# Softmax of the first two blocks in a buffer of its own, coefficients worked out behind block 0's convolution

**Profiler page.** The page is one execution under the profiler, slowest core; times in us unless marked ns, Lnnn a source line. Parts: engine busy times, 40 slices in busy tenths (PEclk is TensorE's granted clock), DMA queues, the critical chain, the costliest instruction groups (busy, mean ns, idle before and its releaser), DMA issues.

```text
span 1452.0 us, 20462 instructions
## 1 busy us (share of the span) xinstructions
PE 1367.2 (94%) x7040; PEld 1220.0 (84%) x7040; DVE 1244.1 (86%) x1528; ACT 1070.6 (74%) x1388; POOL 457.4 (32%) x285
## 2 busy tenths in 40 slices
PE   2376999999999999999999999999999999999999
PEld 1265889888898988889898888989888898988988
DVE  5699998998989898998989899898989989888621
ACT  3577777878887787888778788877878887777521
POOL 2906242334314233431423343142334314200000
PEclk9688999999999999999999999999999999999999
DMA  8200001000000100000010000001000000000000
GB/s 242 68 2 0 31 1 42 1 31 11 30 11 0 41 0 30 11 30 11 0 41 0 30 11 30 11 0 41 0 30 11 30 11 0 12 0 1 12 12 11
DMA packets 12658, 32.30 MB, mean 22 GB/s; under 512 B 1620, under 2 KB 7378, under 8 KB 12624
## 3 DMA queue, kind: packets, MB, share of 16 engines
q1 hardware_dynamic: 11888, 31.73, 6.7%
q10 hardware_dynamic: 736, 0.12, 0.0%
HBM read 25.55 MB, written 6.29 MB: 22 GB/s over the span
## 4 chain that ended last, share of the span: by engine, by line
PE 76%; DVE 12%; ACT 7%; issue 4%; POOL 1%; DMA 0%; ACTq 0%; DVEq 0%
PE dn L663 32%; PE bank L654 9%; PE bank L655 8%; PE bank L656 8%; PE bank L657 8%; PE bank L658 8%; DVE den L589 4%; ACT seed L471 2%; PE bank L670 2%; DVE num L581 2%; DVE num L578 1%; DVE num L594 1%; ACT L471 1%; DVE num L600 1%; ACT seed L477 1%
## 5 line engine op out<-in xcount | busy, mean ns | idle before, releaser
L663 PE MATMUL dn<-dn_w,num 128*128 128x192 f32 x2048 | 379.3, 330 | 15.9 <-DVE num L600 8.7
L663 PEld LDWEIGHTS dn<-dn_w,num 128*128 128x128 f32 x2048 | 344.1, 192 | 23.3 <-DVE num L600 8.4
L456 ACT ACTIVATE den<-bank,coef 128x512 f32<-128x512 f32 x256 | 175.5, 686 | 177.5 <-PE bank L658 158.7
L663 PE MATMUL dn<-dn_w,glu 128*128 128x192 f32 x1536 | 280.9, 327 | 5.3 <-DVE glu L625 5.3
L663 PEld LDWEIGHTS dn<-dn_w,glu 128*128 128x128 f32 x1536 | 254.3, 190 | 13.2 <-DVE glu L625 9.1
L578 DVE TENSOR_TENSOR num<-num,bank 128x512 f32<-128x512 f32 x256 | 173.9, 679 | 65.2 <-ACT num L458 63.3
L594 DVE SCALAR_TENSOR_TENSOR num<-num,coef,seed 128x1024 f32<-128x1024 f32 x128 | 182.5, 1427 | 40.1 <-ACT seed L477 39.6
L458 ACT ACTIVATE num<-bank,coef 128x512 f32<-128x512 f32 x256 | 199.7, 780 | 0.0
L600 DVE SCALAR_TENSOR_TENSOR num<-den,num 128x1024 f32<-128x1024 f32 x128 | 191.9, 1500 | 0.0
L579 DVE SCALAR_TENSOR_TENSOR den<-den,coef,bank 128x512 f32<-128x512 f32 x256 | 189.0, 738 | 0.0
L581 DVE SCALAR_TENSOR_TENSOR num<-num,coef,bank 128x512 f32<-128x512 f32 x256 | 189.0, 738 | 0.0
(11 more groups left out here) (81 smaller groups left out, 1970.3 us busy)
## 6 DMA issues: line engine op xcount, KB each, us to landing
x_in<-in_x_dram SPq DMA_DIRECT2D x14, 960.0 KB
out_dram<-y_out SPq DMA_DIRECT2D x16, 384.0 KB, 2.3
w_blk<-in_weight_gen_dram SPq DMA_DIRECT2D x15, 112.0 KB, 2.0
dn_w<-in_moe_w_out_dram SPq DMA_DIRECT2D x1, 1536.0 KB, 20.0
dn_w<-in_moe_w_out_dram SPq DMA_DIRECT2D x1, 1152.0 KB, 9.9
num<-in_moe_w_in_dram SPq DMA_DIRECT2D x1, 768.0 KB, 6.1
num<-in_moe_w_in_dram SPq DMA_DIRECT2D x2, 384.0 KB, 7.9
seed<-in_moe_w_gate_dram SPq DMA_DIRECT2D x1, 768.0 KB, 9.6
```

The lines of the kernel that those rows point to most:

```text
L663: done = pe.matmul(banks[:, j // 2, j % 2 * D:(j % 2 + 1) * D], acts[:, j * P:(j + 1) * P], w, start=first and j % 2 == 0, stop=last, skip ...
```

**Old kernel.**

| what | value |
|---|---|
| median of 3 runs | 1454.21 us (1453.73 to 1454.92) |
| profiled execution, its own time | 1453.84 us |
| its span in the trace | 1452.0 us |
| TensorE (PE) busy | 1367.2 us, 94% |
| VectorE (DVE) busy | 1244.1 us, 86% |
| ScalarE (ACT) busy | 1070.6 us, 74% |
| GpSimd (POOL) busy | 457.4 us, 32% |
| chain that ended last | PE 76%, DVE 12%, ACT 7%, issue 4%, POOL 1% |
| PE busy, first three of 40 slices (36.3 us each) | 20%, 30%, 70% |
| PE busy, slices behind them | 60%, then 90% or more |

**Task.**

```python
def _attn_ref(x, weight_gen):                 # x [2, 4096, 192], weight_gen [2, 4096, 8, 7]
    w = weight_gen - np.max(weight_gen, axis=-1, keepdims=True)
    w = np.exp(w)
    w = w / (np.sum(w, axis=-1, keepdims=True) + 1e-09)
    # out[s] = sum over k of w[s, :, k] * x_pad[s + k], head by head (8 heads of 24)

def _moe_ref(x, w_in, w_out, a, b):           # w_in [192, 2048]
    h = x @ w_in
    P = a[0] + a[1] * h + a[2] * h * h + a[3] * h * h * h
    Q = 1.0 + np.abs(b[0]) * np.abs(h) + np.abs(b[1]) * h * h
    return (P / (Q + 1e-06)) @ w_out

def _moe2_ref(x, w_gate, w_val, w_out, rms_g):  # w_gate, w_val [192, 1536]
    xn = x / np.sqrt(np.mean(x * x, axis=-1, keepdims=True) + 1e-06) * rms_g
    g = xn @ w_gate
    return (g / (1 + np.exp(-g)) * (xn @ w_val)) @ w_out
```

**Change tried.** Block 0's softmax now works on a buffer `w_first` that holds the logits of blocks 0 and 1, so that one set of operations does both; the lists' softmax entries start at block 2 and `w_blk` is loaded with block 2's logits first. Block 1's convolution reads its taps from `w_first`. The three operations on the coefficients stand behind block 0's convolution and the first two remainders.

```diff
@@ -92,7 +92,8 @@
 STORE_LAG = 2
 
 ONCE = ("piece",)
-FROM_BLOCK_1 = ("peak", "less", "exp", "inverse", "norm", "mul", "add", "xpose", "x_high", "x_low")
+FROM_BLOCK = {"peak": 2, "less": 2, "exp": 2, "inverse": 2, "norm": 2,
+              "mul": 1, "add": 1, "xpose": 1, "x_high": 1, "x_low": 1}
 LAG = {(name, n): lag for name, n, lag in PE_PROGRAM}
 
 
@@ -105,7 +106,7 @@
             if name in ONCE:
                 there = isinstance(i, int) and i == lag
             elif isinstance(i, int):
-                there = (1 if name in FROM_BLOCK_1 else 0) <= i - lag <= last
+                there = FROM_BLOCK.get(name, 0) <= i - lag <= last
             else:
                 there = True
             if there:
@@ -168,13 +169,13 @@
         stage = sb("stage", [P, 2, F2])
 
         x_in = sb("x_in", [P, XW])
-        w_blk = sb("w_blk", [P, SLOTS * HK])
+        w_blk, w_first = sb("w_blk", [P, SLOTS * HK]), sb("w_first", [P, 2 * SLOTS * HK])
         conv = sb("conv", [P, SLOTS, D + DB])
         prod = sb("prod", [P, 2, ROW])
         xn_t = sb("xn_t", [P, SLOTS, D + DB])
         y_out = sb("y_out", [P, SLOTS, D])
         square = sb("square", [P, SLOTS, D])
-        peaks, totals = sb("peaks", [P, SLOTS * H]), sb("totals", [P, SLOTS * H])
+        peaks, totals = sb("peaks", [P, 2 * SLOTS * H]), sb("totals", [P, 2 * SLOTS * H])
 
         ident = sb("ident", [P, P])
         coef = sb("coef", [P, 16])
@@ -192,6 +193,7 @@
         dn2 = ctx.enter_context(nc.psum_tensor("dn2", [P, 2, T], F32))
 
         small_in = sem("small_in")
+        wgen_first = sem("wgen_first")
         wgen_in = sem("wgen_in")
         piece_in = [sem(f"piece_in{n}") for n in range(8)]
         down_in = [sem(f"down_in{n}") for n in range(2)]
@@ -266,8 +268,10 @@
         def chunk(ring, n, width=1):
             return ring[:, n * T:(n + width) * T]
 
-        def taps_of(k):
-            return w_blk[:, :].rearrange("p (a k) -> p a k", k=K)[:, :, k:k + 1]\
+        def taps_of(k, blk):
+
+            early = isinstance(blk, int) and blk < 2
+            return (w_first[:, blk * SLOTS * HK:(blk + 1) * SLOTS * HK] if early else w_blk[:, :]).rearrange("p (a k) -> p a k", k=K)[:, :, k:k + 1]\
                 .broadcast_to([P, SLOTS * H, D // H])
 
         def rows_of(k):
@@ -290,18 +294,25 @@
             return blk * 16 + 80 if not isinstance(blk, int) or blk else 48
 
 
-        logits = w_blk[:, :].rearrange("p (a k) -> p a k", k=K)
-
-        def over_taps(groups):
-            return groups[:, :].unsqueeze(2).broadcast_to([P, SLOTS * H, K])
+        def soft(blk):
+            taps, groups = (w_first, 2 * SLOTS * H) if isinstance(blk, int) and blk == 0 else (w_blk, SLOTS * H)
+            return taps[:, :].rearrange("p (a k) -> p a k", k=K), peaks[:, 0:groups], totals[:, 0:groups]
+
+        def soft_count(blk):
+            return blk if not isinstance(blk, int) or blk else 1
+
+        def over_taps(groups, taps):
+            return groups.unsqueeze(2).broadcast_to(list(taps.shape))
 
         def less_peak(eng, blk):
-            wait(eng, sm_peak, blk + 1)
-            eng.tensor_tensor(logits, logits, over_taps(peaks), ALU.subtract).then_inc(sm_less, 1)
+            taps, peak, _ = soft(blk)
+            wait(eng, sm_peak, soft_count(blk))
+            eng.tensor_tensor(taps, taps, over_taps(peak, taps), ALU.subtract).then_inc(sm_less, 1)
 
         def normalise(eng, blk):
-            wait(eng, sm_inverse, blk + 1)
-            eng.tensor_tensor(logits, logits, over_taps(totals), ALU.mult).then_inc(sm_norm, 1)
+            taps, _, total = soft(blk)
+            wait(eng, sm_inverse, soft_count(blk))
+            eng.tensor_tensor(taps, taps, over_taps(total, taps), ALU.mult).then_inc(sm_norm, 1)
 
         block = ctx.enter_context(nc.Block())
 
@@ -331,15 +342,16 @@
             sp.dma_start(dst[:, :, :], src).then_inc(down_in[0], 16)
             sp.wait_ge(conv0_ready, 1)
             load_first(1)
-            sp.dma_start(w_blk[:, :], w_rows[:, SLOTS * HK:2 * SLOTS * HK]).then_inc(wgen_in, 16)
+            sp.dma_start(w_blk[:, :], w_rows[:, 2 * SLOTS * HK:3 * SLOTS * HK]).then_inc(wgen_in, 16)
             src, dst = DOWN[1]
             sp.dma_start(dst[:, :, :], src).then_inc(down_in[1], 16)
 
             def load(i):
 
                 sp.wait_ge(tap_ready, i * K + K)
-                sp.dma_start(w_blk[:, :], w_rows[:, bass.ds(i * SLOTS * HK + 2 * SLOTS * HK, SLOTS * HK)])\
-                  .then_inc(wgen_in, 16)
+                if not isinstance(i, int) or i > 0:
+                    sp.dma_start(w_blk[:, :], w_rows[:, bass.ds(i * SLOTS * HK + 2 * SLOTS * HK, SLOTS * HK)])\
+                      .then_inc(wgen_in, 16)
                 sp.dma_start(x_in[:, :], x_rows[:, bass.ds(i * ROW + (2 * SLOTS - HALO) * D, XW)])\
                   .then_inc(x_in_ready, 16)
 
@@ -386,13 +398,13 @@
             def tap_product(blk, k):
                 if k == 0:
                     wait(pool, x_in_ready, x_count(blk))
-                    wait(pool, sm_norm, blk + 1)
+                    wait(pool, sm_norm, soft_count(blk))
                     wait(pool, xt_ready, blk * 2)
-                    pool.tensor_tensor(conv_heads, slot_heads(rows_of(0)), slot_heads(taps_of(0)), ALU.mult)                        .then_inc(tap_ready, 1)
+                    pool.tensor_tensor(conv_heads, slot_heads(rows_of(0)), slot_heads(taps_of(0, blk)), ALU.mult)                        .then_inc(tap_ready, 1)
                 else:
                     if k >= 3:
                         wait(pool, tap_sum, (blk - 1) * (K - 2) + k - 2)
-                    pool.tensor_tensor(by_head(prod[:, k % 2, :]), rows_of(k), taps_of(k), ALU.mult)\
+                    pool.tensor_tensor(by_head(prod[:, k % 2, :]), rows_of(k), taps_of(k, blk), ALU.mult)\
                         .then_inc(tap_ready, 1)
 
             def tap_add(blk, k):
@@ -420,7 +432,7 @@
 
         @block.scalar
         def _(act):
-            act.dma_start(w_blk[:, :], w_rows[:, 0:SLOTS * HK]).then_inc(wgen_in, 16)
+            act.dma_start(w_first[:, :], w_rows[:, 0:2 * SLOTS * HK]).then_inc(wgen_first, 16)
             act.dma_start(A_RAW, a.partition_broadcast(P)).then_inc(small_in, 16)
             act.dma_start(B_RAW, b.partition_broadcast(P)).then_inc(small_in, 16)
             g_col = rms_g.rearrange("(d o) -> d o", o=1)
@@ -429,8 +441,9 @@
                 act.dma_start(coef[half * DB:(half + 1) * DB, 13:14], g_col[DA:D, :]).then_inc(small_in, 16)
 
             def exponentials(blk, _):
-                wait(act, sm_less, blk + 1)
-                act.activation(w_blk[:, :], w_blk[:, :], ACT.Exp).then_inc(sm_exp, 1)
+                taps, _, _ = soft(blk)
+                wait(act, sm_less, soft_count(blk))
+                act.activation(taps, taps, ACT.Exp).then_inc(sm_exp, 1)
 
             def piece_high(_, n):
                 act.wait_ge(piece_in[n], 16 * len(PIECES[n][0]))
@@ -510,16 +523,21 @@
         @block.vector
         def _(dve):
             def softmax_peak(blk, _):
-                wait(dve, wgen_in, blk * 16 + 16)
-                dve.tensor_reduce(peaks[:, :], logits, axis=AX_X, op=ALU.max).then_inc(sm_peak, 1)
+                taps, peak, _ = soft(blk)
+                if isinstance(blk, int) and blk == 0:
+                    dve.wait_ge(wgen_first, 16)
+                else:
+                    wait(dve, wgen_in, blk * 16 - 16)
+                dve.tensor_reduce(peak, taps, axis=AX_X, op=ALU.max).then_inc(sm_peak, 1)
 
             def softmax_inverse(blk, _):
-                wait(dve, sm_exp, blk + 1)
-                dve.tensor_reduce(totals[:, :], logits, axis=AX_X, op=ALU.add).then_inc(sm_total, 1)
-                wait(dve, sm_total, blk + 1)
-                dve.tensor_scalar(peaks[:, :], totals[:, :], 1e-9, None, ALU.add).then_inc(sm_guard, 1)
-                wait(dve, sm_guard, blk + 1)
-                dve.reciprocal(totals[:, :], peaks[:, :]).then_inc(sm_inverse, 1)
+                taps, guarded, total = soft(blk)
+                wait(dve, sm_exp, soft_count(blk))
+                dve.tensor_reduce(total, taps, axis=AX_X, op=ALU.add).then_inc(sm_total, 1)
+                wait(dve, sm_total, soft_count(blk))
+                dve.tensor_scalar(guarded, total, 1e-9, None, ALU.add).then_inc(sm_guard, 1)
+                wait(dve, sm_guard, soft_count(blk))
+                dve.reciprocal(total, guarded).then_inc(sm_inverse, 1)
 
             def piece_low(n):
                 dve.wait_ge(whi, n + 1)
@@ -528,24 +546,18 @@
             dve.memset(coef[:, 14:15], EPS_Q)
             softmax_peak(0, 0)
             less_peak(dve, 0)
-            dve.wait_ge(small_in, 16 * 5)
-            dve.tensor_scalar(A_NEG, A_RAW, -1.0, None, ALU.mult)
-            dve.tensor_scalar(B_ABS, B_RAW, -1.0, None, ALU.mult).then_inc(coefs, 1)
-            dve.wait_ge(coefs, 1)
-            dve.tensor_tensor(B_ABS, B_ABS, B_RAW, ALU.max).then_inc(coefs, 1)
```

(11 more changed lines are left out.)

**Estimate beforehand.** The head was taken to be bound by order, not throughput: 12.6 us saved less 0.3 for a later transfer, 1454.2 - 12.3 = 1441.9. Predicted 1441.8 us, 1439.6 to 1444.6 in 8 of 10 cases.

**Outcome.** New time over old: 0.9935, so faster.

The changed kernel took 1444.99 us (median of 4 runs, 1444.48 to 1445.34) beside 1454.34 us for the kernel before (4 runs, 1453.73 to 1454.92): a ratio of 0.9935, 95% interval 0.9918 to 0.9953. It is 9.35 us faster, where 12.4 us had been forecast, and lies 0.4 us above the range.

A forecast was written before the change was run, and what follows sets the result against it.

The forecast's parts named there:

- The cause of the gain: Head of the program: block 0's first linear pass on ScalarE stands behind block 1's exponential, which waits for GpSimd's subtraction at 44.45.
- The size of the start: Without that exponential, the linear pass follows ScalarE's last weight piece at 32.78, about 12.6 us earlier; Horner moves to about 34.2.
- a later transfer: The doubled first transfer at the start may delay the weight pieces by 0.3 us, taken off the 12.6 saved.
- The small part: Block 0's convolution starts about 1 us earlier without the wait for small coefficients, but gains nothing behind the transfer-bound last weight piece.
- The step that failed: Block 0 behind the first Horner step, a chain between VectorE, ScalarE and TensorE, should move as a whole, about 12.6 us.
- its slack of some 6 us: GpSimd beside VectorE: block 1's transposes move to about 80, convolution ended at 73.56; rival with GpSimd slowed gives 1457, slower 0.02.
- the blocks go on at the old pace: Behind the head, later blocks keep their pace, so the 12.3 us saved stay to the end: 1441.9 us.

**Why the prediction had the gain right and its size wrong.**

The forecast was 1441.8 us, within 1439.6 to 1444.6; the kernel took 1444.99.

**The cause of the gain was right.** The kernel went from 1454.34 to 1444.99 us because block 0's first linear pass on ScalarE no longer stands behind block 1's exponential, which waited for four weight remainders on GpSimd. That pass moved from 45.36 to 33.30, 12.06 us. With a single wait put back, so that the pass came at 42.91, and all the rest of the change left in, the kernel took 1452.63 us.

**The size of the start was right.** 12.6 us less 0.3 for a later transfer had been forecast, 12.06 came. ScalarE's last weight piece came at 31.91 and not 31.29, 0.62 later, twice what I allowed. That the doubled first transfer delays it isn't shown: in a second trace of the changed kernel it came at 30.55. Moving the last two pieces behind the linear passes put the first pass at 28.25 and so showed that the transfer is what binds it.

**The small part was right.** Block 0's convolution started at 9.16 instead of 10.68, where 1 us had been forecast, and this gained nothing that the runs can tell: with the coefficients put back in their old place the changed kernel took 1445.40 us (1443.38 to 1446.53). In the kernel before, the same move alone was worth 1.7 us (1452.84), because there the chain ran through GpSimd's remainders and not through a transfer.

**The step that failed** was that the work behind, in block 0, moves as a whole: the sum had no term for what VectorE newly loses to GpSimd. VectorE's first Horner step (the first step of the rational activation) moved by 12.06 us, and GpSimd's convolution of block 1 by 4.2 us (47.26 to 43.06), as it still waits for its remainders. So the two came to lie over each other in another way. A VectorE step of 128x1024 with both tensors in SBUF waits until the GpSimd operation under way has ended. The first six such steps took 15.3 us instead of 12.0, and of the 12.06 us 2.69 were gone at 66.76, at the step behind the six. Less these 2.69, the measured time would be 1442.3 us, an estimate, and within the range. With most of block 1's convolution left out the six took 7.3 us and the kernel 1440.15 us. With three of the remainders moved into VectorE's idle time, so that the convolution began at 38.73, nothing left out, they took 13.8 us, 1.2 us of the lead went instead of 2.69, and the kernel took 1443.04 us. The intervals of this ratio (0.9906 to 0.9934) and of the changed kernel's (0.9918 to 0.9953) overlap, so it is the trace that ties it to the cause. A second trace of the changed kernel lost the same, 2.5 us (a lead of 13.42 and then 10.88).

I had seen the contention, but from one side only: I counted GpSimd's product of 2.41 instead of 1.54 us as GpSimd's loss and asked whether its slack of some 6 us would hold. It held: the convolution ended at 71.31 and its transposes came at 84.55, 13 us later. The rows of the kernel before had the other side too: VectorE steps of 2.82 us, where the same step took 1.2 to 1.3 us with GpSimd idle.

The Trainium skill, page "SBUF — State Buffer", section "SBUF: two separate sides", has this as a rule: a VectorE operation with two SBUF inputs and a GpSimd operation that reads SBUF need one pair of ports, the one that starts first has it for its whole instruction, and the other "fully blocks". The traces agree: with the remainders of GpSimd started early, a VectorE operation on two columns took 3.37 us instead of 0.16, and Horner steps, which read one operand from PSUM, kept their 0.67 to 0.74 us beside remainders of GpSimd.

**That the blocks go on at the old pace was right, but for one stretch that isn't the change's.** A further 1 us (lead 9.35 to 8.36) went between 147 and 196 in the first trace, where TensorE ran at its lower level (0.63 us a matmul instead of 0.39) from 151.0 to 154.8. In the second trace of the same kernel that stretch ran at the higher level after the same idle time of 2.30 us, and the loss was absent. Seven of the twelve traces have it, that of the kernel before with only the coefficients moved among them (1.0 us there too), and the trace of the kernel before hasn't. So it is a matter of the single execution, and comparing two single traces puts 1 us too much or too little on a change. The kernel before itself seems to have both: 21 executions of it, timed together, fell into 10 from 1453.59 to 1454.00 us and 11 from 1454.51 to 1455.07, with none between. No run forced the stretch, and its share in the medians isn't known.

**The range was too narrow**, by 0.4 us, and the missing term of 2.69 us alone is more than that. It also took no account of the scatter. The first linear pass now takes over that of the transfers: the last piece came at 31.91 and at 30.55 in two traces of one kernel, and at 33.46 in a third with the coefficients in their old place. The second set of the changed kernel spread over 1442.89 to 1446.96 us, 4.1 us, where the kernel before, timed alongside, kept within 2.2 us (1453.58 to 1455.73). That the transfer is the cause of this wider spread is argued and not shown: the kernel before with the coefficients alone moved doesn't start behind that transfer, and its 11 times spread over 3.1 us.

**What to carry to other kernels.**

When a change lets one engine start earlier, list which engines do not move with it, and read every pair of VectorE and GpSimd operations that will newly overlap: in these traces a VectorE operation with two SBUF operands waited for the rest of GpSimd's current operation (2.82 us instead of 1.2), and one that reads PSUM took no longer (0.67 to 0.74 us). Put GpSimd's long operations beside VectorE's PSUM work, or give the short ones to VectorE where it idles. When a freed start becomes bound by a transfer, widen the range by the scatter of the transfer, here 1.36 us between two traces of one kernel. And a difference of 1 us between two single traces is put down to the change only when further executions show it too.

**What the runs showed of the hardware.**

- The wait of VectorE goes by GpSimd's operation, not by VectorE's: 3.37 us for two columns behind a remainder of 3.43 us.
- The landing of the same weight piece varied by 1.36 us between two executions of one kernel, and TensorE's lower clock fell on a stretch at 151 us in one of them and not in the other; together they moved the time by 2.45 us (1445.34 and 1442.89).
- That lower stretch, some 3.5 us long and worth 1.0 to 1.1 us, came at the same place of the program in seven of twelve traces, with variants of either kernel among them, and not in the other five. The idle time of TensorE ahead of it doesn't tell them apart: 1.78 to 2.32 us with it, 1.50 to 2.33 without.
